# A linear-attention and two-MLP kernel: VectorE builds the second chunk's product tree, and the lead-in is placed anew

### What does this kernel compute?

```python
def _attn_ref(r, k, v, w, u):                 # B, H, S, D = 2, 8, 768, 48
    for t in range(S):
        cur = einsum('bhd,bhe->bhde', u * k[t], v[t])
        y[t] = einsum('bhd,bhde->bhe', r[t], state + cur)
        state = w[t][..., None] * state + einsum('bhd,bhe->bhde', k[t], v[t])

def _moe_ref(x, w_gate, w_val, w_out, rms_g):  # x: 1536 x 384, d_ff 1536
    xn = x / sqrt(mean(x * x, -1) + 1e-6) * rms_g
    g = xn @ w_gate
    return (silu(g) * (xn @ w_val)) @ w_out

def _moe2_ref(x, w_a, w_b, w_out):
    return ((x @ w_a) * (x @ w_b)) @ w_out
# reference: moe2(moe(attention rearranged to tokens x 384))
```

### What does the change do?

The second chunk's tree is built by VectorE in the lead-in, at place 13, behind one low part of the weights; GpSimd no longer builds it. Four low parts at place 13 become one, two follow at place 28, and the later ones move about one step back; two high parts leave the lead-in for the first step. Turning k comes ahead of the first chunk's sums, its copy ahead of the root. The Silu table is loaded behind the root, and the first state is copied by ScalarE, not VectorE. The dummies in front of the first gate are taken out, and six instead of eight stand behind the state's products. The load of the second k is issued ahead of the later raw weights.

```diff
--- before.py
+++ after.py
@@ -64,12 +64,12 @@
 
 STEADY = dict(diag=(9, None), r_flat=(13, 13), k_token=15, kt_copy=(15, 16), attend=18, evict=(18, 19),
               sums=(19, 21), s_update=22, mean=22, inverse=23, newton=25, norm=27, split=28, bonus=33)
-FIRST = dict(diag=(9, None), r_flat=(None, None), k_token=19, kt_copy=(21, 21), state=22, attend=16, evict=(17, 18),
-             sums=(None, None), s_update=29, mean=18, inverse=20, newton=22, norm=24, split=25, bonus=29)
+FIRST = dict(diag=(9, None), r_flat=(None, None), attend=16, k_token=17, evict=(17, 18), kt_copy=(19, 19),
+             sums=(None, None), mean=18, inverse=20, state=21, s_update=22, newton=22, norm=24, split=25, bonus=28)
 LATER = 1
 SECOND_DIAG = 11
 
-WARM_FIRST, WARM_LEVEL, WARM_TAIL, WARM_BETWEEN = 16, 3, 0, 8
+WARM_FIRST, WARM_LEVEL, WARM_TAIL, WARM_BETWEEN = 16, 3, 0, 6
 CONSTS = C + T + NM * T // 2
 STEP_W = 2 * DM
 NSTEPS = 3 * NJ // 2
@@ -104,11 +104,12 @@
 
 ORDER2 = sorted(range(NSTEPS), key=free_step)
 
-EARLY_HI = {0: (0, 1, 2, 3), 17: (4,), 19: (5,)}
-EARLY_LO = {13: (0, 1, 2, 3), 28: (4,)}
-FIRST_HI = {0: (6, 7), 1: (8, 9), 2: (10,), 5: (11, 12), 6: (13,), 7: (14, 15), 8: (16,), 9: (17,)}
-FIRST_LO = {0: (5,), 1: (6,), 2: (7,), 3: (8,), 4: (9, 10), 5: (11,), 6: (12, 13), 7: (14,), 8: (15,), 9: (16,),
+EARLY_HI = {0: (0, 1, 2, 3)}
+EARLY_LO = {13: (0,), 28: (1, 2)}
+FIRST_HI = {0: (4, 5), 1: (6, 7), 2: (8,), 3: (9,), 4: (10,), 5: (11, 12), 6: (13,), 7: (14, 15), 8: (16,), 9: (17,)}
+FIRST_LO = {0: (3,), 1: (4,), 2: (5, 6), 3: (7,), 4: (8, 9), 5: (10,), 6: (11, 12), 7: (13, 14), 8: (15,), 9: (16,),
             10: (17,)}
+NEXT_TREE = 13
 
 
 def h_slots():
@@ -457,10 +458,8 @@
             sp.wait_ge(raw1_in[RAW_SLOTS - 2], 16)
             load_v(1)
             load_r(1)
-            for s in range(RAW_SLOTS, RAW_SLOTS + 3):
-                raw_load(s)
             load_k(1)
-            for s in range(RAW_SLOTS + 3, NSTEPS):
+            for s in range(RAW_SLOTS, NSTEPS):
                 raw_load(s)
             for q in range(1, NQ):
                 if q + 1 < NQ:
@@ -528,14 +527,14 @@
                     tree_step(0, li)
                 for c in range(B):
                     update_k(0, li, c)
-            build_tree(1)
-            pool.wait_ge(tree_done, 2 * NL)
             pool.wait_ge(u_done, B)
             nc.gpsimd.memset(place["flat"][ROWB // 2:ROWB], 0.0).then_inc(pool_set, 1)
             pool.wait_ge(pool_set, 4)
             for q in range(1, NQ):
                 if q > 1:
                     build_tree(q)
+                else:
+                    pool.wait_ge(tree_done, 2 * NL)
                 for li in range(NL):
                     for c in range(B):
                         if q < NQ - 1 or li < NL - 1:
@@ -624,15 +623,27 @@
                     if q:
                         evict(q, c)
                     square(q, c)
-                if q == 0 and k == plan(q)["state"]:
-                    nc.scalar.activation(hid[:, 0, 0:1], ones[:, 0:1], ACT.Silu)
-                if k == plan(q)["bonus"] and q < NQ - 1:
-                    bonus_k(q + 1)
                 if k == plan(q)["inverse"]:
                     act.wait_ge(ms_read, q + 1)
                     nc.scalar.activation(square_sum, inv, ACT.Abs_reciprocal_sqrt).then_inc(root_done, 1)
+                if q == 0 and k == plan(q)["state"]:
+                    nc.scalar.activation(hid[:, 0, 0:1], ones[:, 0:1], ACT.Silu)
+                if q == 0 and k == plan(q)["s_update"]:
+                    first_state()
+                if k == plan(q)["bonus"] and q < NQ - 1:
+                    bonus_k(q + 1)
                 if k in range(plan(q)["split"], plan(q)["split"] + KD):
                     split_x_hi(q, k - plan(q)["split"])
+
+            def first_state():
+
+                act.wait_ge(u_done, B)
+                act.wait_ge(pool_set, 3)
+                up = a_ps[1][:, 0:B * PAIRS * D].rearrange("p (g e) -> p g e", g=B * PAIRS)
+                both = st.rearrange("p c g e -> p (c g) e")
+                for rows in HALF:
+                    last = nc.scalar.activation(both[rows, :, rows], up[rows], ACT.Copy)
+                last.then_inc(s_upd, B)
 
             def bonus_k(q):
 
@@ -810,20 +821,16 @@
                 dve.wait_ge(y_done, chunk_n(q, B - 1))
                 up = a_ps[1][:, 0:B * PAIRS * D].rearrange("p (g e) -> p g e", g=B * PAIRS)
                 both = st.rearrange("p c g e -> p (c g) e")
-                if q == 0:
-                    dve.wait_ge(pool_set, 3)
-                    for rows in HALF:
-                        last = nc.vector.tensor_copy(both[rows, :, rows], up[rows])
-                else:
-                    for rows in HALF:
-                        own = both[rows, :, rows]
-                        tot = block_products(C)[rows].rearrange("p (g o) -> p g o", o=1)\
-                            .broadcast_to([D, B * PAIRS, D])
-                        ins = nc.vector.tensor_tensor(own, own, tot, ALU.mult)
-                    link(ins)
-                    for rows in HALF:
-                        own = both[rows, :, rows]
-                        last = nc.vector.tensor_tensor(own, own, up[rows], ALU.add)
+                dve.wait_ge(s_upd, chunk_n(q - 1, B - 1))
+                for rows in HALF:
+                    own = both[rows, :, rows]
+                    tot = block_products(C)[rows].rearrange("p (g o) -> p g o", o=1)\
+                        .broadcast_to([D, B * PAIRS, D])
+                    ins = nc.vector.tensor_tensor(own, own, tot, ALU.mult)
+                link(ins)
+                for rows in HALF:
+                    own = both[rows, :, rows]
+                    last = nc.vector.tensor_tensor(own, own, up[rows], ALU.add)
                 last.then_inc(s_upd, B)
 
             def sum_squares(q, c):
@@ -844,7 +851,7 @@
                     copy_diag(q, B - 1)
                 for c in batches_at(q, k, "sums"):
                     sum_squares(q, c)
-                if k == plan(q)["s_update"] and q < NQ - 1:
+                if k == plan(q)["s_update"] and 0 < q < NQ - 1:
                     update_state(q)
                 if k == plan(q)["inverse"]:
                     dve.wait_ge(ms_done, q + 1)
@@ -897,10 +904,21 @@
                     half = x2[:, m, item_cols(n)]
                     nc.vector.tensor_tensor(half, half, o_ps[m][:, N:2 * N], ALU.add).then_inc(o_copied, 1)
 
+            def build_second_tree():
+
+                dve.wait_ge(w_in, 32)
+                dve.wait_ge(k_upd, update_n(0, NL - 1, B - 1))
+                for n, L in enumerate(LEVELS):
+                    if n:
+                        dve.wait_ge(tree_done, NL + n)
+                    double_products(nc.vector, L).then_inc(tree_done, 1)
+
             for k in range(SLOTS):
                 attention(0, k)
                 for n in EARLY_LO.get(k, ()):
                     split_lo(n)
+                if k == NEXT_TREE:
+                    build_second_tree()
             def step(n, j):
                 i = n * NJ + j
                 both = hid[:, i % 2, 0:width(n)]
@@ -1093,6 +1111,7 @@
                 if q == 0 and k == plan(q)["state"]:
                     for c in range(B):
                         state_product(q, c)
+                    keep_warm(WARM_BETWEEN)
 
             def three(o, w, f, hi, lo, start, stop):
 
@@ -1145,7 +1164,6 @@
             keep_warm(WARM_FIRST)
             for k in range(SLOTS):
                 attention(0, k)
-            keep_warm(WARM_BETWEEN)
 
             def step(n, j):
                 i = n * NJ + j
```

### What does the profiler show before the change?

One profiled execution on the slowest core, in us unless ns is written; L12 is line 12 of the kernel. 1 busy time (PEld: TensorE's weight loads), 2 busy tenths in 40 slices (PEclk: granted clock), 3 DMA queues, 4 the chain that ended last, 5 costly groups with the idle time before them and its releaser, 6 DMA issues.

```text
span 574.3 us, 13916 instructions
## 1 busy us (share of the span) xinstructions
PE 553.8 (96%) x5966; PEld 488.5 (85%) x5966; DVE 300.8 (52%) x557; ACT 234.5 (41%) x509; POOL 102.4 (18%) x132
## 2 busy tenths in 40 slices
PE   7889999999999999999999999999999999999997
PEld 7787898898989888988899998888888888888886
DVE  6989777946693769368634676312232212312211
ACT  2562864364345535552753565211232221321122
POOL 5945221540252036104300000000000000000000
PEclk9889999999999999999999999999999999999999
DMA  7562360121102110210005600000001000010001
GB/s 209 185 188 69 100 155 1 36 62 35 33 4 62 35 35 2 65 33 4 2 8 229 266 2 1 0 1 0 1 0 56 1 1 0 2 55 1 0 1 55
DMA packets 10621, 28.64 MB, mean 50 GB/s; under 512 B 1760, under 2 KB 4672, under 8 KB 9792
## 3 DMA queue, kind: packets, MB, share of 16 engines
q1 hardware_dynamic: 10160, 27.17, 15.0%
q10 hardware_dynamic: 400, 0.58, 0.4%
HBM read 24.90 MB, written 2.36 MB: 47 GB/s over the span
## 4 chain that ended last, share of the span: by engine, by line
PE 79%; DVE 12%; issue 4%; ACT 3%; POOL 1%; DVEq 0%; ACTq 0%; POOLq 0%
PE g_ps L1099 8%; PE v_ps L1099 8%; PE g_ps L1100 8%; PE g_ps L1101 8%; PE v_ps L1101 7%; PE v_ps L1100 7%; PE o_ps L1105 7%; PE o_ps L1100 4%; PE o_ps L1101 4%; PE o_ps L1099 4%; PE o_ps L1106 3%; DVE arena L758 2%; PE g_ps L1142 2%; PE a_ps L976 2%; DVE diag L778 2%
## 5 line engine op out<-in xcount | busy, mean ns | idle before, releaser
L914 DVE TENSOR_TENSOR hid<-v_ps,hid 128x256 f32<-128x256 f32 (+1 forms) x108 | 55.4, 513 | 192.4 <-PE v_ps L1101 172.8
L715 ACT ACTIVATE h_both<-hid 128x256 fp32r<-128x256 f32 (+1 forms) x108 | 52.8, 488 | 172.9 <-DVE hid L914 169.1
L1099 PE MATMUL g_ps<-x_hi,w_hi 128*128 128x256 f32 (+1 forms) x324 | 105.0, 324 | 2.7 <-ACT hid L699 2.1
L1099 PE MATMUL v_ps<-x_hi,w_hi 128*128 128x256 f32 (+1 forms) x324 | 105.2, 325 | 0.0
L1100 PE MATMUL g_ps<-x_lo,w_hi 128*128 128x256 f32 (+1 forms) x324 | 103.1, 318 | 0.0
L1100 PE MATMUL v_ps<-x_lo,w_hi 128*128 128x256 f32 (+1 forms) x324 | 103.0, 318 | 0.0
L1101 PE MATMUL g_ps<-x_hi,w_lo 128*128 128x256 f32 (+1 forms) x324 | 103.0, 318 | 0.0
L1101 PE MATMUL v_ps<-x_hi,w_lo 128*128 128x256 f32 (+1 forms) x324 | 103.0, 318 | 0.0
L699 ACT ACTIVATE hid<-g_ps 128x256 f32<-128x256 f32 (+1 forms) x108 | 49.0, 453 | 123.6 <-PE g_ps L1101 123.2
L523 POOL TENSOR_TENSOR arena<-arena 112x256 f32<-112x256 f32 x82 | 75.3, 931 | 112.8 <-PE a_ps L976 100.2
L924 DVE TENSOR_TENSOR h_both<-hid,h_both 128x256 fp32r<-128x256 f32 (+1 forms) x108 | 59.2, 548 | 46.4 <-ACT h_both L715 46.1
(11 more groups left out here) (97 smaller groups left out, 694.5 us busy)
## 6 DMA issues: line engine op xcount, KB each, us to landing
x<-wts SPq DMA_DIRECT2D x18, 384.0 KB, 3.5
arena<-wts SPq DMA_DIRECT2D x6, 1152.0 KB, 11.8
arena<-w_t SPq DMA_DIRECT2D x6, 448.0 KB, 3.9
arena<-r_t SPq DMA_DIRECT2D x12, 192.0 KB, 3.7
arena<-k_t SPq DMA_DIRECT2D x5, 448.0 KB, 4.9
arena<-v_s SPq DMA_DIRECT2D x5, 384.0 KB, 3.4
out<-x SPq DMA_DIRECT2D x4, 384.0 KB, 3.4
arena<-v_first SPq DMA_DIRECT2D x2, 384.0 KB, 4.3
```

Of the source, the lines that this page charges most:

```text
L715: nc.scalar.activation(h_part(i, h_hi), hid[:, i % 2, 0:width(n)], ACT.Copy)\
L914: nc.vector.tensor_tensor(both, v_ps[:, 0:width(n)], both, ALU.mult).then_inc(hid_done, 1)
L1099: nc.tensor.matmul(o, w_hi[w][:, f], hi, start=start, stop=False)
```

### How fast was the old version?

| what | us |
|---|---|
| median of three runs | 575.12 |
| the profiled execution | 576.13 |
| its span | 574.3 |
| TensorE busy with matmuls | 553.8 (96%) |
| VectorE busy | 300.8 (52%) |
| ScalarE busy | 234.5 (41%) |
| GpSimd busy | 102.4 (18%) |
| turning the first chunk's k on TensorE (L995, x8) | 0.93, at 30.20 |
| copying it out on ScalarE (L622, x2) | 0.96, at 32.34 |
| Silu table load on ScalarE | 1.28, at 33.31 |
| first state's products on TensorE (L1011, x32) | 0.93, at 33.34 |
| first state's copies on VectorE (L816, x2) | 1.12, at 37.78 |

### Did it help?

The kernel now needs 0.65% more time.

The changed kernel takes 579.01 us, the median of seven runs (578.48 to 580.8), against 576.01 of the kernel before (573.8 to 576.57, seven runs). The ratio, formed from the means of the runs, is 1.0065, 95% interval 1.0046 to 1.0084: slower by 3.0 us by the medians, by 3.8 by the means. The profiled execution has a span of 577.9 us against 574.3, 3.6 us more.

A forecast was written before the change was run, and what follows sets the result against it. It took VectorE's lead-in chain and the dummies before the first gate, then busy VectorE, as bounds. Gate -1.6 plus 0.5 given back made -1.1, 574.0; 0.3 more for state copies gave 573.7 us, range 571.2 to 576.5.

The forecast's parts named there:

- the 1.6 us won at the first gate: End of lead-in: without dummies and three low parts the first gate's product ends some 1.6 us earlier, and later work follows.
- the 0.5 us given back in the steps behind it: Later low parts, two at the lead-in's end and one more in step 2, return 0.5 of the 1.6 us.
- its rival: First gate: without dummies TensorE idles, its clock falls, the first 36 products slow down, +2 us; over 0.5% slower given 0.09.
- the extra low part in step 2: Step 2 holds one more low part, 0.87 us, where VectorE has no idle time.
- 3.3 us: Lead-in: estimated time for VectorE to build the tree, against 6.23 us on GpSimd.
- 4.0 us of low parts: Lead-in: time removed from VectorE by moving three low parts, at their mean of 1.33 us.
- the 0.8 that it went on with: Lead-in: the inverse could start about 0.8 us earlier, before allowing for turned k ahead of the sums.
- The inverse's gain of 0.5 us: Lead-in: with turned k ahead of the sums on TensorE, the inverse starts only about 0.5 us earlier.
- The 0.3 us for the first state's copies on ScalarE: The lead of these copies perhaps saves 0.3 us more, taking 574.0 to 573.7 us.
- The rival: Slower side: +2 us from the clock at the gate, +1 us from moved low parts, 576.5; over 0.5% slower given 0.09.

### Why was the prediction wrong?

The forecast was 573.7 us, within 571.2 to 576.5; the kernel takes 579.01, with a ratio of 1.0065 to the kernel before. Two terms of its sum failed: the 1.6 us won at the first gate, of which 0.1 was left, and the 0.5 us given back in the steps behind it, which were 3.6. The second is the larger and makes the loss. (Steps are counted from 0.)

**The main cause.** The change moves splits of weights, two low parts on VectorE and two high parts on ScalarE, out of the lead-in into the first item's steps, where the interleaved attention of the second chunk already fills VectorE and, ahead of the Silus of steps 4 and 5, ScalarE. With the new places of the splits alone put into the kernel before (and the second k loaded earlier) it took 578.97 us against 575.45, a ratio of 1.0056, with the tree on GpSimd and all dummies in place. The changed kernel with the splits at their old places, and the second k still loaded earlier, took 577.56, and between step 2 and step 9 it lost nothing, where the changed kernel loses 3.6 us.

**The earlier gate.** The forecast said that the first gate's products end 1.6 us earlier and the rest follows. The gate does start 1.8 us earlier, at 35.66 us instead of 37.45. But TensorE idles for 1.95 us ahead of it, three products run at full clock, and then the granted clock falls to half (0.57 and 0.58 of full speed from 36 to 40 us). The gate's last product starts 1.0 us earlier, and VectorE's gating product only 0.12 us. "TensorE: Matmul & The Clock Gate" in the Trainium skill (section "What's actually happening") lists two states, 1.2 GHz for an idle array and 2.4 GHz for a busy one; the spacings of 0.21 and 0.12 us agree. The forecast had this as its rival, with the right mechanism, and put 2 us on it; the 15 products at the half clock, 0.09 us more each, make 1.4. The 1.6 us also rested on the late start of the kernel before, at 37.45 behind its dummies. These ran at the half clock in that execution and took 3.60 us; in the kernel before with only the splits moved they ran at the full clock, took 2.05 us, and the gate started at 36.01 with all of them in place. With eight dummies put back, the gating product came 2.1 us earlier, 0.9 of which was there already ahead of the edit. Still the kernel took 579.19 us, and its two runs with a mean granted clock of 1.000 took 577.48 and 578.91, against 574.8 to 575.86 for such runs of the kernel before. So the clock is not the loss.

**What is given back.** This is the step that failed most. The forecast put it at 0.5 us and looked at one place in the steps, the extra low part in step 2. That one cost 0.8 us: the gating product of step 3 went from 57.73 to 58.50. Three more places were left out. In steps 3 and 4 ScalarE splits a high part (0.84 us each) between the attention's copies and the next Silu, where it had none; that Silu is on the path, and it went from 62.46 to 64.10 and from 67.81 to 70.20. With the high parts alone moved back, 1.6 of the 3.6 us came back in the trace and the time was 578.01. In step 7 a second low part stands in front of the third chunk's inverse, and both are slower: 2.30 us for two against 0.96 for one, which makes the Silu of step 9 3.49 us late, 1.1 more. The whole, 0.8 and twice 0.84 and 1.1, is 3.6 us where the sum had 0.5.

The stretching of that pair was not tested apart: GpSimd's tree for the third chunk runs beside it in the changed kernel. The lead-in shows the same. The four low parts took 5.33 us (1.33 each) in the kernel before, beside GpSimd's tree, and 3.92 us (0.98 each) in the changed kernel with the splits at their old places, where GpSimd builds no tree there. "Advanced Engine Details and Errata" in the Trainium skill (section "GPSIMD Details") says that the two engines share a read and a write interface and conflict when VectorE's instruction has two SBUF inputs, as a low part has; these numbers agree with it.

**The tree on VectorE.** The forecast estimated 3.3 us; it took 2.37, against 6.23 on GpSimd. (4.0 us of low parts less 3.3 is 0.7, not the 0.8 that it went on with.) In the changed kernel the tree is hidden, as VectorE then still waits 1.39 us for the sums. With the splits at their old places it is not: the inverse starts at 33.06, 1.5 us later than before, of which about 0.9 is the tree's, and that kernel is 2.3 us behind by step 2, the half clock included. The inverse's gain of 0.5 us was forecast and 0.22 measured. The 0.3 us for the first state's copies on ScalarE were not tested apart.

**The size of it.** The rival put 1 us on the moved low parts and nothing on the high parts, and so named 576.5. Each engine's queue had to be followed through all twelve steps, for the low parts and the high parts; the forecast named one low part in one step.

### What carries over to other kernels?

When work is moved from a lead-in into a pipelined loop, go through every step that gets more of it, on each engine, and ask what stands behind it in that engine's queue: here 0.84 us on ScalarE in front of a Silu cost its full length, though ScalarE is busy only 41% of the span. When a consumer is to start earlier and the filler in front of it is dropped, look at the granted clock behind the gap that is left; here an earlier start of 1.8 us went into products at half speed. Before several rearrangements are judged as one, time alone the one that makes room for the others.

### What did the runs show of the hardware that was not expected?

In the changed kernel the granted clock fell only after the first three gate products: these stood 0.19 and 0.12 us apart, right behind 1.95 us of idle time, and those from 36.80 on 0.21 us apart, until about 39.6 us. Even the same sixteen dummy instructions took 3.60 us in one kernel (granted clock 0.61 and 0.54 in the stretches from 34 to 38 us) and 2.05 us in another (1.00), starting at 34.20 us in both. TensorE had stood idle for 2.21 us shortly ahead of them in the first and for 1.06 us in the second.

The stretches at the half clock do not lie at the same place in each execution. Besides those named, the granted clock was 0.50 from 14 to 16 us in the kernel before and in the one with only the splits moved, and 1.00 there in the changed kernel; with the splits put back it was 0.50 from 24 to 26 us, where all the others had 1.00.

The same instructions of the first chunk's levels ended up to 1.8 us apart in six executions of nearly the same kernels (VectorE's copy at their end starts at 23.64 to 25.47 us). Medians of a few runs do not resolve a change of 1 us here; the growth between two places of one trace does.
